# Where ScalarE rounds the last two weight tiles of a mix: between the first ring tiles, or after them

**Profile.** One profiled execution on the slowest core, in us unless ns is written; L12 is line 12 of the kernel. 1 busy time (PEld: TensorE's weight loads), 2 busy tenths in 40 slices (PEclk: granted clock), 3 DMA queues, 4 the chain that ended last, 5 costly groups with the idle time before them and its releaser, 6 DMA issues.

```text
span 373.6 us, 6127 instructions
## 1 busy us (share of the span) xinstructions
PE 362.3 (97%) x2454; PEld 337.8 (90%) x2454; DVE 226.6 (61%) x314; ACT 139.1 (37%) x227; POOL 141.9 (38%) x102
## 2 busy tenths in 40 slices
PE   6899999999999997999999999999999999999996
PEld 5678777778999997999999998998899999999996
DVE  3847967774799899679855451542451148266514
ACT  1557566578522301355342521463327111102100
POOL 4457965424896793087051510137015000000000
PEclk9999999999999998999999999999999999999999
DMA  8974645510392400032111410005000000000304
GB/s 293 391 241 127 187 143 176 199 52 0 98 324 72 139 5 2 0 114 71 41 58 57 128 42 2 0 19 178 2 0 3 0 2 0 2 0 0 145 26 168
DMA packets 17451, 32.73 MB, mean 88 GB/s; under 512 B 2064, under 2 KB 5776, under 8 KB 17424
## 3 DMA queue, kind: packets, MB, share of 16 engines
q1 hardware_dynamic: 16848, 31.73, 25.5%
q10 hardware_dynamic: 576, 0.63, 0.5%
HBM read 29.20 MB, written 3.15 MB: 87 GB/s over the span
## 4 chain that ended last, share of the span: by engine, by line
PE 74%; POOL 11%; issue 7%; DVE 4%; ACT 2%; DMA 1%; ACTq 0%; POOLq 0%; DVEq 0%
PE bank L546 46%; PE ypair L546 15%; PE bank L517 6%; POOL aop L1004 3%; POOL wtok L999 2%; PE ypair L491 2%; POOL qs L973 2%; PE bank L450 2%; POOL ks L985 1%; DVE zr L843 1%; POOL spare L1012 1%; DMA qdec<-in_q_decay 1%; POOL spare L1014 1%; PE ypair L481 1%; PE bank L504 1%
## 5 line engine op out<-in xcount | busy, mean ns | idle before, releaser
L546 PE MATMUL bank<-aop,ring 128*128 128x384 f32 x198 | 36.9, 343 | 2.9 <-DVE x L926 2.9
L546 PE MATMUL bank<-wtok,ring 128*128 128x384 f32 x216 | 39.5, 335 | 0.1
L546 PEld LDWEIGHTS bank<-aop,ring 128*128 128x128 f32 x198 | 35.8, 195 | 3.2 <-issue 3.2
L546 PE MATMUL bank<-wsg_hi,ring 128*128 128x384 f32 x144 | 38.3, 334 | 0.0
L546 PEld LDWEIGHTS bank<-wtok,ring 128*128 128x128 f32 x216 | 37.6, 188 | 0.5 <-DVE ring L827 0.4
L827 DVE TENSOR_TENSOR ring<-zr,ring 128x512 fp32r<-128x512 f32 x24 | 33.1, 1414 | 5.2 <-ACT ring L688 4.8
L827 DVE TENSOR_TENSOR ring<-x,ring 128x768 fp32r<-128x768 f32 x16 | 18.0, 1136 | 22.1 <-ACT ring L688 22.1
L688 ACT ACTIVATE ring<-x 128x768 fp32r<-128x768 f32 x16 | 13.4, 844 | 36.1 <-PE bank L546 36.1
L546 PEld LDWEIGHTS bank<-wsg_hi,ring 128*128 128x128 f32 x144 | 26.2, 188 | 0.0
L992 POOL TENSOR_TENSOR zr<-xn,cos 128x512 f32<-128x512 f32 x12 | 17.4, 1451 | 22.5 <-ACT cos L678 22.5
L546 PE MATMUL bank<-ring,wch_hi 128*128 128x384 f32 x96 | 24.4, 334 | 0.0
(11 more groups left out here) (133 smaller groups left out, 880.3 us busy)
## 6 DMA issues: line engine op xcount, KB each, us to landing
q_in<-in_qT SPq DMA_DIRECT2D x12, 256.0 KB, 4.6
kT_in<-in_kT SPq DMA_DIRECT2D x12, 256.0 KB, 5.0
v_in<-in_v SPq DMA_DIRECT2D x12, 256.0 KB, 3.7
outT<-x SPq DMA_DIRECT2D x16, 192.0 KB, 1.9
k_in<-in_k SPq DMA_DIRECT2D x11, 256.0 KB, 5.6
stage<-in_w_tok_rT SPq DMA_DIRECT2D x6, 384.0 KB, 6.3
stage<-in_w_sgT SPq DMA_DIRECT2D x6, 384.0 KB, 3.1
stage<-in_w_in SPq DMA_DIRECT2D x8, 256.0 KB, 2.7
```

The source lines that it names most:

```text
L546: mm = pe.matmul(banks[p.bank0 + n][:, 0:cols], still[a], move[w], start=(k == 0 and j == 0 and (p.name != "tok" or p.fresh)), stop=(k == ...
```

**Old kernel.**

| what | value |
|---|---|
| time, median of 3 runs | 375.18 us (374.02 to 377.19) |
| the profiled execution: time, span | 375.42 us, 373.6 us |
| PE busy, 87 to 104 us / 104 to 143 us / 143 to 180 us | 17.00 / 36.01 / 37.00 us |
| DVE busy in the same stretches | 10.88 / 37.60 / 31.49 us |
| ACT busy in the same stretches | 12.36 / 8.30 / 14.90 us |
| POOL busy in the same stretches | 12.62 / 32.80 / 15.70 us |
| granted TensorE clock in the same stretches | 1.00 / 0.99 / 0.96 |
| PE's only wait between 84 and 180 us | 2.9 us, ended by DVE's addition of a bank to x |

**Computes.**

```python
theta = x @ w_theta
zr = x * cos(theta)
zi = x * sin(theta)
yr = np.einsum('ts,bsd->btd', w_tok_r, zr)
yi = np.einsum('ts,bsd->btd', w_tok_i, zi)
u = x + yr + yi
out = u + np.maximum(u @ w_ch, 0.0)
```

**Modification.** Ring tiles 2, 3 and 4 are now rounded by ScalarE with nothing between them. Weight tiles 4 and 5 (counted from 0) of w_tok_r, rounded behind ring tiles 2 and 3 before, come behind ring tiles 5 and 6. Each of jobs 0 to 5 comes behind a ring tile whose number is higher by one: job 0 behind tile 7 in place of 6, up to job 5 behind tile 12 in place of 11. RING is 5. The orders of the other engines stay.

```diff
-            then = {6: A11A12, 7: A11A12 + 1, 8: A11A12 + 2, 9: S2S1, 10: S2S1 + 1, 11: S2S1 + 2,
+            then = {7: A11A12, 8: A11A12 + 1, 9: A11A12 + 2, 10: S2S1, 11: S2S1 + 1, 12: S2S1 + 2,
                     22: S3S4, 23: S3S4 + 1, 24: S3S4 + 2, 25: A22, 26: A22 + 1}
             for p, until in zip(phases, split_until):
                 while r < until:
                     split(r)
                     if r in then:
                         operand(then[r])
-                    elif (n_split < first["ch"] or r > max(then) and n_split < first["in_v"]
+                    elif (r >= RING and n_split < first["ch"] or r > max(then) and n_split < first["in_v"]
                           or r >= mix_over and n_split < first["sg"]):
                         split_weight(n_split)
                         n_split += 1
```

**Estimate beforehand.** TensorE was taken as the bound nearly everywhere, waiting once, 2.89 us, for VectorE to empty the mix's first bank. The terms 0 + 1.0 + 0.4 = 1.4 us delay that bank, giving 376.6 us, range 374.4 to 378.8.

**After the run.** Run time went up by 0.51%.

| | before | after |
|---|---|---|
| time, median (lowest to highest), 19 runs each | 376.81 us (374.02 to 379.51) | 377.95 us (376.54 to 382.05) |
| ratio, 95% interval | | 1.0051 (1.0028 to 1.0075) |
| span of the profiled execution | 373.6 us | 374.7 us |

The change makes the kernel slower by 0.5%: 1.9 us (0.0051 x 376.8), interval 1.1 to 2.8 us. The ratio is not that of the two medians, which differ by 1.1 us only (1.0030), and neither do the two profiled executions differ by more than 1.1 us; so the size of the loss is less sure than its direction.

A forecast was written before the change was run, and what follows sets the result against it.

The forecast's parts named there:

- mechanism: Before the mix's first bank: ring tile 13, rounded behind job 5, reaches VectorE late; TensorE's wait grows to about 4.3 us.
- early gain: Early in the mix: VectorE's 2.63 us of idle time at 99.73 goes but returns at ring tile 9, worth 0.
- late cost: At ring tile 13: VectorE idles about 1.0 us, and its low part beside a wide GpSimd operation takes about 0.4 us more.
- strongest way to the other side: Early in the mix: VectorE's 2.63 us carried through, TensorE's wait nearly vanishes, 372.6 us; faster by over 1% had chance 0.04.

**Why the prediction was right.**

The forecast was 376.6 us against 375.18 us, a ratio of 1.0038, "within 1%" at 0.86; the measured ratio is 1.0051 (1.0028 to 1.0075), and both the range of 374.4 to 378.8 us and the direction held. The mechanism held as well; that the size came out so near is in part luck, since an early gain that was put at 0 and a loss by the clock that was left out pull in opposite directions. The median of the kernel before also rose from 375.18 us in its first 3 runs to 376.81 us over 19, a rise that is larger than the distance of 1.35 us between the forecast and the measured 377.95 us.

- **The main cause.** ScalarE takes its work in the order of its program. The change puts the rounding of the last operand that needs a sum by GpSimd (job 5) between ring tiles 12 and 13, so tile 13 waits for that sum. VectorE idles 0.95 us for it (none before), needs 1.92 us in place of 1.50 for its low part, empties the mix's first bank that much later, and TensorE waits 4.25 us in place of 2.89. With this one job moved behind tile 14 and all else as changed, the first product started 1.4 us earlier into the mix (52.97 against 54.37 us) and the ratio to the kernel before fell from 1.0051 to 0.9973. With the later jobs alone the ratio was 1.0062 (1.0030 to 1.0093); with the moved weight tiles alone 0.9991 (0.9964 to 1.0017).
- **The late cost, said to be 1.0 us of idle time and 0.4 us of slower work.** Measured 0.95 and 0.42 us. Reading the new order off the old rows worked: GpSimd's sums end one period of 5.9 us later each, because the third plain operand is now rounded behind tile 9 and its low part takes the place of the first low part that needs a sum.
- **The early gain, said to be worth 0.** The forecast was that ring tiles 3 and 4, rounded ahead of the weight tiles, spare VectorE 2.63 us of waiting which come back in full at tile 9. Measured 0.4 us of gain. It was right that the 2.63 us can't be carried through: tile 9 waits until TensorE has finished the first phase. What was missed is that VectorE was late for TensorE inside that phase. The weight loads waited 0.4 us for tile 5's low part, 30 matmuls took 5.70 us, and 5.36 with the ring tiles first. So the start of the product moved by 1.0 us (53.35 to 54.37 us into the mix) and not by 1.4, though TensorE's wait did grow by 1.36 us: it also began 0.34 us sooner.
- **A term that the sum lacked: the clock.** Around the wait TensorE's granted clock falls to 0.50, the lower level, and comes back some 3.4 us later, in one of the six profiled executions 6.8 us later. In the two profiled executions of before and after this costs about the same, 7.73 and 7.89 us for the first product against 6.32 us in an execution where the clock stayed up. Over the timed runs it does not: the mean granted clock was 0.9948 before, with a wait of 2.9 us (29 runs, 8 of them at 1.000, so the wait seems not to bring the clock down every time), and 0.9906 after, with 4.25 us (18 of 19 runs at 0.991 or below, none at 1.000). With the weight tiles alone moved, or with job 5 put behind tile 14, the wait was 2.8 to 2.9 us and the clock 0.9951 and 0.9953; with the later jobs alone 4.26 us and 0.9910; with a wait of 0.64 us 0.9990. The profiled execution of the kernel after is the only one at 0.995 and its fastest at 376.54 us, so no trace shows the usual one. Among runs with the same clock of 0.991 the mean time was 377.5 us before (7 runs) and 378.2 us after (13 runs), 0.7 us apart, less than the 1.9 us over all runs. That part of the loss comes by the clock is therefore likely, but not shown: no run holds the clock and changes the wait.
- **The strongest way to the other side, 372.6 us** by carrying VectorE's early 2.63 us through, did not come true: the 6.95 us that ScalarE waits for TensorE ahead of tile 9 (7.29 us before the change) cut it off.

**What to carry to other kernels.**

Where an engine takes its work in a fixed order, look at what stands behind each instruction that waits for another engine: here the rounding of job 5 at 132.83 us, which TensorE doesn't use before its third product of half matrices at about 158 us, held back a ring tile that was due at once. Place such an instruction behind the last tile that can be made ready before its input is there: with jobs 4 and 5 behind ring tiles 13 and 14 the time was 1.2% below that of the kernel before (ratio 0.9884, 0.9855 to 0.9913), and the part behind the first product took as long as ever (223.0 us). A gain of idle time early in a stage is worth only what reaches the next hand-over: follow it to the first wait that it can't pass.

**What the runs showed of the hardware.**

- VectorE's subtraction of two 128x512 operands in SBUF took 0.68 us while GpSimd waited and mostly 1.50 to 2.34 us beside GpSimd's operations on SBUF; GpSimd's sum of 384 columns took 1.46 us beside such subtractions of VectorE and 1.01 us beside VectorE's emptying of banks, which has one operand in SBUF. The Trainium skill, "SBUF — State Buffer", section "Who interferes with whom", says that a VectorE instruction with two SBUF inputs contends with a GpSimd instruction that reads SBUF. The traces agree. In this kernel a wait of VectorE that falls into GpSimd's idle time costs more than its length: with the last one gone, too, 0.94 us of waiting, two more of VectorE's operations ran at 0.68 us and the product started 2.2 us earlier.
- A short wait of TensorE can cost more than its length: in five traces with 2.8 to 4.3 us of idle time the first product took 7.7 to 9.1 us, in the one with 0.64 us it took 6.3 us. The fall of the clock is not certain, though: 8 of 29 runs of the kernel before had a mean granted clock of 1.000.
- Two of the six profiled executions reached the mix 2.1 to 2.5 us later than the other four, in a part that is the same in all. In both, some of TensorE's early matmuls took up to twice as long (16 of them 2.08 us in place of 1.16, and 1.98 in place of 1.09). The starts of the product are counted from the start of the mix for that reason.
